# Attention and dense layer in one program per engine: the last attention steps interleaved with the first block of the dense layer

**Profile.** How to read it: one execution, slowest core, us unless ns; L and a number is a source line. 1 busy time by engine, 2 the same in 40 slices (tenths; PEclk the granted TensorE clock), 3 DMA queues, 4 the chain that set the end, 5 groups by cost and what they waited for, 6 DMA issues and landing times. The chain is left out here.

```text
span 1783.2 us, 30325 instructions
## 1 busy us (share of the span) xinstructions
PE 1719.3 (96%) x9347; PEld 1440.6 (81%) x9348; DVE 1156.8 (65%) x2000; ACT 756.7 (42%) x1744; POOL 453.9 (25%) x578
## 2 busy tenths in 40 slices
PE   7999999996999999999999999999899999999996
PEld 6888888884788887888878888878678888888785
DVE  5888888885777877777777877777533233232232
ACT  5777777773444443444444444433211111111121
POOL 2222222222333232323232323320211121221211
PEclk9999999998999999999999999999899999999998
DMA  4444344433444453535354545332261115113800
GB/s 161 142 142 159 128 158 145 138 116 113 179 168 165 144 182 129 183 135 188 136 171 142 180 139 189 137 113 95 78 231 36 47 43 220 47 36 131 324 32 17
DMA packets 82829, 241.55 MB, mean 135 GB/s; under 512 B 16065, under 2 KB 16450, under 8 KB 77392
## 3 DMA queue, kind: packets, MB, share of 16 engines
q1 hardware_dynamic: 72400, 212.29, 34.4%
q0 software_dynamic: 10368, 28.53, 4.8%
HBM read 144.28 MB, written 98.65 MB: 136 GB/s over the span
## 5 line engine op out<-in xcount | busy, mean ns | idle before, releaser
L904 PE MATMUL ps_y<-weights,g_hi 128*128 128x512 f32 x1152 | 358.1, 392 | 11.6 <-DVE g_lo L1181 11.5
L798 POOL TENSOR_TENSOR e_split<-e_split 128x512 fp32r<-128x512 f32 x128 | 165.1, 1290 | 455.6 <-ACT e_split L1009 455.6
L904 PEld LDWEIGHTS ps_y<-weights,g_hi 128*128 128x128 f32 x1152 | 217.0, 189 | 59.9 <-DVE g_lo L1181 15.0
L1003 ACT ACTIVATE angle<-angle,half_pi 128x512 f32<-128x512 f32 x144 | 104.5, 725 | 303.9 <-DVE angle L1201 303.9
L904 PE MATMUL ps_y<-weights,g_lo 128*128 128x512 f32 x576 | 225.5, 392 | 0.0
L891 PE MATMUL ps_h<-x_hi,weights 128*128 128x512 f32 x640 | 213.9, 396 | 9.2 <-DVE x_lo L1167 9.2
L1491 PE MATMUL ps_out<-weights,t_hi 128*128 (+1 forms) x624 | 197.9, 398 | 2.0 <-DVE t_lo L1679 2.0
L891 PE MATMUL ps_h<-x_odd,weights 128*128 128x512 f32 x768 | 187.4, 393 | 0.0
L1475 PE MATMUL ps_hid<-weights,r_hi 128*128 (+1 forms) x624 | 172.5, 399 | 5.6 <-DMA weights<-expert_weights_split 3.7
L1189 DVE TENSOR_SCALAR turns<-turns 128x512 f32<-128x512 f32 x144 | 72.4, 503 | 144.8 <-ACT turns L991 133.5
L891 PEld LDWEIGHTS ps_h<-x_odd,weights 128*128 128x128 f32 x768 | 142.4, 188 | 29.0
(11 more groups left out here) (218 smaller groups left out, 3074.8 us busy)
## 6 DMA issues: line engine op xcount, KB each, us to landing
expert_weights_split<-e_split SPq DMA_DIRECT2D x128, 512.0 KB, 2.7
weights<-expert_weights_split SPq DMA_DIRECT2D x40, 1024.0 KB, 6.3
e_split<-in_moe_w SPq DMA_DIRECT2D x128, 256.0 KB, 2.7
vv<-in_v_pad SPq DMA_DIRECT2D x32, 640.0 KB, 3.9
x_rows<-place SPq DMA_DIRECT2D x11, 1024.0 KB, 5.4
place<-in_qk_t SPq DMA_DIRECT2D x16, 576.0 KB, 5.8
qk<-in_qk_t SPq DMA_DIRECT2D x16, 576.0 KB, 6.1
x_transposed<-room POOLq DMA_DIRECT2D x32, 288.0 KB, 5.6
```

The source lines that it names most:

```text
L798: nc.gpsimd.tensor_tensor(e_split[f % 2][:, 1, :], e_split[f % 2][:, 1, :].bitcast(F32), e_split[f % 2][:, 0, :].bitcast(F32), ALU.subtrac ...
L904: ins = nc.tensor.matmul(ps_y[j][:, :], x, wout_s[:, f, s, :], start=(f == 0 and n == 0), stop=(f == FT - 1 and n == 2))
L1003: nc.scalar.activation(angle[f % 2][:, :], angle[f % 2][:, :], ACT.Sin, bias=half_pi[:, 0:1], scale=-1.0).then_inc(cos_done, 1)
```

**Timings so far.**

| | before |
|---|---|
| time, median of 3 | 1782.19 us (1780.97 to 1786.41) |
| the profiled execution | 1784.82 us |
| its span | 1783.2 us |
| TensorE busy | 1719.3 us, 96% |
| VectorE busy | 1156.8 us, 65% |
| ScalarE busy | 756.7 us, 42% |
| GpSimd busy | 453.9 us, 25% |
| mean granted TensorE clock | 0.987 of full |

**Reference program.**

```python
# attention: 8 x 8 heads, 576 rows of 64; phi gives 2 x 128 features
def phi(x):
    proj = np.einsum('bhsd,df->bhsf', x, w_phi)
    proj = proj - np.max(np.abs(proj), axis=-1, keepdims=True)
    return np.concatenate([np.exp(proj), np.exp(-proj)], axis=-1)
q_p, k_p = (phi(q), phi(k))
kv = np.einsum('bhsf,bhsd->bhfd', k_p, v)
z = np.sum(k_p, axis=2)
num = np.einsum('bhsf,bhfd->bhsd', q_p, kv)
den = np.einsum('bhsf,bhf->bhs', q_p, z)[..., None] + 1e-06
attn = num / den
# dense layer on 4608 rows of 512: w_in (512, 2048), w_out (2048, 512)
x = attn.transpose(0, 2, 1, 3).reshape(4608, 512)
h = x @ w_in
x2 = (h * np.cos(h)) @ w_out
# routed layer: 8 experts, w1 (512, 1024), w2 (1024, 512), one expert per row
logits = x2 @ w_gate + modality_bias[modality_id]
e_idx = np.argmax(logits, axis=1)
out[rows of e] = gate * (np.maximum(x2[rows of e] @ w1[e], 0.0) @ w2[e])
```

**Patch.** The two last attention steps move out of the attention's pipeline into the block of the dense layer, so that the two programs of an engine are one and the meeting of engines between them falls away. On TensorE the order is now: step LAST up to the last transposes ("begin"), hidden 0, the first half of the numerators of the last pair ("end"), hidden 1, step BEYOND, hidden 2, outputs 0. ScalarE makes all of x_hi of the first block inside step LAST, ahead of two of the three exponentials of the queries, GpSimd makes all of x_lo (before it shared this with VectorE), and x is loaded into the buffer of x_lo and no longer into `place`. For this the buffers are laid out anew. The load of the second x block, the small constants, the numbers table and the split of the gate move later in the first block. Two further parts: in each block `count` and `place_rows` come one slice earlier on VectorE (and `rank` on TensorE), and in the routed layer the lists are turned one tile earlier. The diff, without what is only indented anew or moved:

```diff
+        logitsT = part(BLK)
+        numbers_i = part(N_ALL).bitcast(I32)
...
-                step((PAIRS // 2, 0), False, True, True)
-                step((PAIRS // 2, 1), False, False, True)
-
-            with nc.Block() as block:
...
-                    sp.dma_start(x_raw, x_blocks[:, :, 0:BLK]).then_inc(x_in, 16)
...
+                    if part != "end":
                         key_values(0)
                         project(0)
                         project(1)
...
                         transpose_q(2)
                         project(2)
+                    if part != "begin":
                         numerators(0)
...
+                    if part != "end":
                         exp_k(pair_before, 2)
                         exp_q(0)
                         denominators(1)
+                        between()
                         exp_q(1)
                         exp_k(now, 0)
                         exp_q(2)
                         exp_k(now, 1)
+                    if part != "begin":
                         denominators(0)
...
+                    if part != "end":
                         subtract_max(0)
                         subtract_max(1)
                         normalise(1, between=copy_kv)
                         subtract_max(2)
+                    if part != "begin":
                         normalise(0)
...
+                    def load_first():
+
+                        sp.wait_ge(kv_done, PAIRS - 1)
+                        sp.wait_ge(qT_done, NC * (PAIRS - 1))
+                        sp.wait_ge(proj_done, NC * PAIRS)
+                        for s in range(2):
+                            sp.wait_ge(xo_stored[s], 16 * (PAIRS_PER_BATCH // 2))
+                        sp.dma_start(x_lo[0][:, :, :].bitcast(F32), x_blocks[:, :, 0:BLK]).then_inc(x_in, 16)
...
+                            if first and f == 3:
+
+                                sp.wait_ge(num_done, 4 * PAIRS)
+                                sp.wait_ge(xo_done, 4 * PAIRS)
+                                load_x(1, 1)
+                                load_small()
-                            if f == 2 and split:
+                            if f == 2 and split and not first:
                                 load_x(i + 1, 1 - b)
...
+                            if first and f == 1:
+                                step(BEYOND, False, False, True)
+                            if first and f == 3:
+                                make_numbers()
+                            if first and f == 7:
+                                split_gate()
...
+                    for c in range(KD):
+                        split_rows(0, 0, c)
+                    step(LAST, False, True, True)
                     blocks(pool, body)
...
                             if f == 0 and first:
-                                if c % 2:
-                                    pe.wait_ge(xlo_pool, c // 2 + 1)
-                                else:
-                                    pe.wait_ge(xlo_dve, c // 2 + 1)
+                                pe.wait_ge(xlo_pool, c + 1)
...
                         for j in range(BT):
+                            if f == 0 and first and j == BT - 1:
+
+                                pe.wait_ge(xo_done, 4 * PAIRS)
...
                         for f in range(FT):
+                            if first and f == 0:
+
+                                pe.wait_ge(w_lo_done, PAIRS)
+                                pe.wait_ge(pm_done, NC * PAIRS)
+                                pe.wait_ge(kexp_done, NC * PAIRS)
                             hidden(i, b, f, first)
+                            if first and f == 0:
+                                step(LAST, False, True, True, part="end")
+                            if first and f == 1:
+                                step(BEYOND, False, False, True)
                             if f >= 2:
-                                outputs(i, f - 2)
+                                outputs(i, f - 2, first=first)
...
-                                if f == TURN_AT + 3:
+                                if f == TURN_AT + 2:
                                     rank(i)
...
+                    def split_first():
+                        for c in range(KD):
+                            split_rows(0, 0, c)
+
+                    step(LAST, False, True, True, part="begin", between=split_first)
                     blocks(act, body)
...
-                            if first and f == 4:
+                            if first and f == 6:
                                 make_constants()
...
                                 if f == TURN_AT + 1:
                                     choose(i)
-                                if f == TURN_AT + 2:
                                     count(i)
-                                if f == TURN_AT + 4:
+                                if f == TURN_AT + 3:
                                     place_rows(i)
...
-                        first_after = isinstance(t, int) and t == EARLY - 1
-                        if first_after:
+                        turn_here = isinstance(t, int) and t == EARLY - 2
+                        if t is not None:
+                            transpose_rows(t + 1, 1 - odd)
+                        if turn_here:
                             turn_lists()
-                        elif t is not None:
-                            transpose_rows(t + 1, 1 - odd)
...
-                        if first_after:
-                            transpose_rows(t + 1, 1 - odd)
```

More of the change, by code:

```diff
@@ L164, in pb @@
                 return a.enter_context(nc.psum_tensor(name, [P, 512], F32))
[L166 to L173, removed]
+            sem = new_sem
             eq = [sb(f"eq{i}", [P, 2, QK]) for i in range(2)]
@@ L180, in attention_then_two_moe_layers @@
             rden = [sb(f"rden{i}", [P, SEQ // 2]) for i in range(2)]
+            qk1 = sb("qk1", [P, QK])
+            vv0, pm0 = sb("vv0", [P, SLOTS, P]), sb("pm0", [P, TILES, FEAT])
+            kp = [sb(f"kp{i}", [P, TILES, 2, FEAT]) for i in range(2)]
+            vv1, pm1 = sb("vv1", [P, SLOTS, P]), sb("pm1", [P, TILES, FEAT])
+            qk, vv, pm = [qk0, qk1], [vv0, vv1], [pm0, pm1]
             q_neg, k_neg, k_pos = ([small[:, (2 * n + i) * TILES:(2 * n + i + 1) * TILES] for i in range(2)]
@@ L188, in attention_then_two_moe_layers @@
             ps_kv = pb("ps_kv")
-            ps_num = [pb(f"ps_num{i}") for i in range(2)]
+            ps_num1, ps_num0 = pb("ps_num1"), pb("ps_num0")
+            ps_num = [ps_num0, ps_num1]
             consts = sem("consts")
@@ new lines, in attend_sp, with load_constants, fill_tables, step @@
+            def attend_sp(sp):
+                def load_constants():
+                    for at in (0, DH):
+                        sp.dma_start(phi[at:at + DH, :], w_phi).then_inc(phi_in, 16)
+                def fill_tables():
+                    sp.wait_ge(empty_made, 1)
+                    for h in range(2):
+                        sp.dma_start(table_fill[h], empty).then_inc(table_set, 16)
+                    sp.dma_start(gate_w[:, :, :], w_gate.rearrange("(k p) e -> p k e", p=P)).then_inc(gate_in, 16)
+                def step(pair, load, mid, last):
+                    n, par = pair
+                    i = num(pair)
+                    if load:
+                        wait(sp, proj_done, NC * (i - 1))
+                        at = i if isinstance(n, int) else bass.ds(i, 1)
+                        src = qk_t[i] if isinstance(n, int) else qk_t[at].rearrange("a p c -> (a p) c")
+                        sp.dma_start(qk[par][:, :], src).then_inc(qk_in[par], 16)
+                        if not mid:
+                            load_constants()
+                        wait(sp, kv_done, i - 1)
+                        src = v_pad[i] if isinstance(n, int) else v_pad[at].rearrange("a p w -> (a p) w")
+                        sp.dma_start(vv[par][:, :, :].rearrange("p t w -> p (t w)"), src).then_inc(v_in[par], 16)
+                        wait(sp, w_lo_done, i)
+                        src = w_out_v[n, :, :] if par else w_in_v[:, bass.ds(n * 512, 512)]
+                        sp.dma_start(w_raw, src).then_inc(w_in_arrived, 16)
+                        if mid and not last:
+                            fill_tables()
+                pipeline(sp, step)
@@ new lines, in attend_pe, with step, project, transpose_q @@
+            def attend_pe(pe):
+                pe.wait_ge(consts, 4)
+                def step(pair, load, mid, last, part=None, between=lambda: None):
+                    n, par = pair
+                    i = num(pair)
+                    mp = before(pair)
+                    mpar = mp[1]
+                    m = num(mp)
+                    def project(c):
+                        if not load:
+                            return
+                        r = (par + c) % 2
+                        if c == 0:
```

(175 more changed lines are left out.)

354 lines of the change are left out of this document (86 added, 268 removed).

**Outcome.** About level: a run takes 0.41% less time than it did.

The changed kernel takes 1774.2 us (median of 11 runs, 1772.32 to 1777.66) against 1781.96 us before (median of 11, 1780.16 to 1786.41): a ratio of 0.9959, with a 95% interval of 0.9952 to 0.9966. That is 7.8 us faster, where 15 us were forecast. The time lies inside the range that was given, but about half of the forecast gain is missing, and the traces show that it isn't missing where the change acts first.

A forecast was written before the change was run, and what follows sets the result against it. TensorE, busy for 96% of the span, was taken as the bound. Overlap 13 to 16 us, clock perhaps 2, routing and lists 0 to 1, less 1 to 2, gave about 15 us gained: 1767 us, range 1760 to 1776.

The forecast's parts named there:

- the sum: Whole kernel: overlap, better clock, routing and lists, less the costs taken back, give a gain of about 15 us.
- its one term for the routing and the lists together: Routing moved by one slice and lists turned a tile earlier: together 0 to 1 us of gain.
- The tail's overlap: Attention's tail into dense layer: `hidden` runs under the tail, first `outputs` starts near 421 to 424 us, 13 to 16 us gained.
- The second x block and GpSimd's extra work: First dense block: x loaded just ahead of its split, and extra GpSimd work in the first slices, cost 1 to 2 us.
- The strongest rival of the prediction: VectorE, `choose` and `count` in one slice: `outputs` held up 2.5 us in eight blocks, about 1787 us; chance of slower 0.02.

**Why the prediction was wrong.**

The forecast was a gain of about 15 us, nearly all of it from overlapping the attention's tail with the first block of the dense layer; 7.8 us were measured. The overlap gave what was forecast and more. The failing step is the sum: it had no term for the new layout of the buffers, which cost 13.9 us, and its one term for the routing and the lists together, 0 to 1 us of gain, was 8.8 us of gain for the routing and a loss of up to 3.8 us for the lists.

**The main cause: the new addresses slow the matmuls of the dense layer, 13.9 us.** The change lays the buffers out anew, and the prediction took no cost for that. Before it, the buffers of the activations (x_hi and x_lo of the even blocks, which `hidden` multiplies, g_hi and g_lo, which `outputs` multiplies) lay multiples of 2048 bytes away from the weights with which they meet in a matmul; after it, 288 bytes more. The time from one 128x512 matmul to the next grew from 227 to 233 ns in `outputs` and in `hidden` on the even blocks, and stayed at 228 ns in `hidden` on the odd blocks, whose x was not moved. With nothing but a wider spacer, which restores the distances, the changed kernel took 1760.27 us instead of 1774.2 us, at 227 ns. With nothing but a shift of the even blocks' x and the buffers behind it by 32 bytes, the old kernel took 1797.97 us instead of about 1783 us, at 233 ns. The two runs show it in both directions. The size isn't certain to more than a few us: between two kernels that both have the lists put back, better distances took off 11.6 us (1770.43 to 1758.87 us). The Trainium skill, in "TensorE: Matmul & The Clock Gate", section "Step-by-step: what each phase is for", says that TensorE reads SBUF through two independent ports, one for the streaming operand and one for the weights. The pace changed all the same with the buffers' places alone, from 227 to 233 ns. Whether the two reads hinder one another isn't shown, nor whether it is the distance from the weights that counts or the moved buffers' own address, since the weights stayed in place in every run.

**The tail's overlap: right, and a little larger.** The prediction had `hidden` run under the tail, two normalisations of 2.9 us each between the slices' chains, and the first `outputs` between 421 and 424 us instead of 437.19 us. It started at 418.41 us, 18.8 us earlier, and at full clock. The second x block and GpSimd's extra work, for which 1 to 2 us were taken back, cost little: with the distances restored, the first block took 88.9 us from its first slice to that of the next block, against 88.6 us before. The kernel with the distances restored and the routing put back, which keeps the overlap and the earlier lists, took 1769.07 us against 1782.4 us before: 13.3 us. In its trace the last slice of the dense layer starts 18.0 us earlier than before (1236.85 against 1254.82 us), and the last ReLU of the routed layer 14.4 us earlier (1741.11 against 1755.53 us), so that some 4 us are lost again in the routed layer.

**The routing one slice earlier: forecast at 0 to 1 us with the lists, measured at 8.8 us of gain.** At each of the two turns of the block loop VectorE starts nothing for some time. With `place_rows`, the last part of the routing, in the last slice this gap was 3.5 us, and TensorE waited 2.5 us, twice. With the routing one slice earlier the gap was 2.4 to 2.5 us, and the waits shrank to 0.4 us or less. Putting the routing back raised the time from 1760.27 to 1769.07 us: two waits of 2.5 us, two stretches at low clock after them, and a wait at the routed layer's start that grew from 2.6 to 4.3 us. In the old kernel the clock fell after only one of the two waits, so not all of the 8.8 us need count in a comparison with it. The strongest rival of the prediction, that `choose` and `count` (the first parts of the routing) in one slice would hold up `outputs` by 2.5 us in each block, looked at the same move and had its sign the wrong way round: after `choose` and `count` VectorE went on to the next slice 0.2 us later, and TensorE didn't wait there. The Trainium skill ("Runtime: NRT & Kernel Launch", section "Instruction fetch mechanics") says that a taken branch to a target outside the fetched pages makes the engine stall for the fetch. The gap of 2.4 to 3.5 us at the loop's turn agrees with that, but no run here separates it from other costs of the turn.

**The lists turned a tile earlier: counted as part of a gain, measured as a loss of 3.8 us.** The lists say which rows the tiles fetch. The transposes that moved ahead of the down product wait 4.2 us for rows whose fetch stands behind the store of the first tile on GpSimd's queue, and a clock of 0.50 follows. With that part put back the changed kernel took 1770.43 us instead of 1774.2 us. Where the distances were mended too, the difference was only 1.4 us (1758.87 against 1760.27 us, with overlapping ranges), since TensorE then waited 4.5 us and not 1.6 us for the routed layer's weights.

The parts are 13.3 us (the overlap, with the lists' loss in it) and 8.8 us (the routing) less 13.9 us (the addresses), which is 8.2 us against 7.8 us measured. That they add up is no check of them, since they are differences along one row of runs from the old kernel to the changed one. The check on the largest comes from outside that row: the 15 us that the shift by 32 bytes cost the old kernel. The prediction priced what moves in time and not what moves in memory.

**What to carry to other kernels.**

When a change lays SBUF out anew, compare the time from start to start of matmuls that the change left alone, before and after, kind by kind. A group of operands whose pace is off while another's isn't points to their addresses, and a spacer tensor tests that in one run. In this kernel a spacer that put the dense layer's buffers a multiple of 2048 bytes from the weights took 14 us off the time, and 512 bytes beyond such a multiple gave the same pace. In a loop of engine programs, leave the last slice of the body light on the engine that feeds TensorE, and put a transpose that needs a fetch behind the work that hides it.

**What the runs showed of the hardware.**

- The pace of back-to-back fp32r matmuls of 128x512 depends on where their operands lie in SBUF. By the distance between streaming and stationary operand it was 227 ns at 0 and 512 bytes beyond a multiple of 2048, 228 to 229 ns at 1280 beyond one (in the routed layer), 233 ns at 32 bytes beyond a multiple of 256, 230 to 233 ns at 64 and 234 to 235 ns at 96. The weights stayed in place in all runs, so the address of the other operand fits as well as the distance. In this kernel the step from 227 to 233 ns costs 12 to 15 us of 1780.
- A wait of TensorE costs more than its length when the clock falls behind it. From the fourth block's first slice to its fifth, 22.9 us became 26.7 us, for a wait that grew from 0.40 to 2.58 us and a granted clock of 0.56 after it. The clock doesn't fall each time: after a wait of 2.56 us in the kernel before it stayed at 1.00, after one of 2.47 us it fell.
